# Cluster attention, experts and a max-of-three layer on one core: GpSimd's first copy placed later, the final layer's first group of rows reordered, the last store split

## The edit

Four things. GpSimd's identity fill of `w_gn` waits for the centroid blocks (`s_cblk`). For the final layer's first group of rows, ScalarE scales the gathered results (`first_scaled`) and VectorE adds them (`first_rows`) between the low parts of the first weights; the transpositions are ordered by row tile (`turn_first`), and fewer filler products run ahead of them (3 for 10). The first group's products go through weights 1, 2 and 3 for two column blocks each before the rest, and the low parts of the output weights follow after the second block's maximum; group 0 stands ahead of the loop, which runs over the groups 1 to 4. In the last group, the second row tile is computed in two halves of 256 columns, and the result leaves in three stores: row tile 0, then each half of row tile 1. The declarations of three semaphores and of `HALVED = DM // 2` are left out here.

```diff
@@ -589,14 +593,22 @@
                 sp.dma_start(f_raw[:, i % 3, :].rearrange("p (c n) -> p c n", n=w.shape[1]),
                              w.rearrange("(c p) n -> p c n", p=P)).then_inc(s_fraw[i % 3], 16)
             sp.sem_inc(s_ffree, 1)
-            with sp.Fori(0, GROUPS) as g:
+            with sp.Fori(0, GROUPS - 1) as g:
                 sp.wait_ge(s_fya, g + 1 + 1)
                 sp.wait_ge(s_fyd, g + 1 + 1)
                 sp.dma_start(out_pd[bass.ds(g, 1)].rearrange("a p t n -> p (a t) n"),
                              y_sb[:]).then_inc(s_fout, 16)
                 sp.wait_ge(s_fout, 16 * g + 16)
                 sp.sem_inc(s_ffree, 1)
+            sp.wait_ge(s_fya, GROUPS + 1)
+            sp.dma_start(out_pd[GROUPS - 1, :, 0], y_sb[:, 0]).then_inc(s_fout, 16)
+            sp.wait_ge(s_fyd, GROUPS + 1)
+            sp.dma_start(out_pd[GROUPS - 1, :, 1, 0:HALVED], y_sb[:, 1, 0:HALVED]).then_inc(s_flast[0], 16)
+            sp.wait_ge(s_fya, GROUPS + 2)
+            sp.dma_start(out_pd[GROUPS - 1, :, 1, HALVED:], y_sb[:, 1, HALVED:]).then_inc(s_flast[1], 16)
             sp.wait_ge(s_fout, 16 * GROUPS)
+            for half in range(2):
+                sp.wait_ge(s_flast[half], 16)
 
 
         @block.gpsimd
...
@@ -608,6 +620,7 @@
 
             pool.wait_ge(s_zero, 4)
             pool.wait_ge(s_ident, 16)
+            pool.wait_ge(s_cblk, 2)
             pool.tensor_tensor(w_gn[:, :, 0:P], ident.unsqueeze(1).to_broadcast([P, H // 2, P]),
                                zeros[:, 0:1].unsqueeze(2).to_broadcast([P, H // 2, P]), ALU.add).then_inc(s_fold, 1)
 
...
@@ -954,7 +967,16 @@
             for t in range(2):
                 pe.matmul(rows_bank(t), last_sel[:, t, :], y_sb[:, 0, :], start=True, stop=True).then_inc(s_lyp, 1)
             pe.wait_ge(s_fh, 2)
-            keep_clock(2, f_hi[0][:, 0:P], f_hi[0][:, 0:512], 10)
+            keep_clock(2, f_hi[0][:, 0:P], f_hi[0][:, 0:512], 3)
+
+            def turn_first():
+                for t in range(2):
+                    pe.wait_ge(s_comb, t + 1)
+                    for c in range(KC):
+                        mm = pe.transpose(xp_bank(c // 2)[:, (c % 2) * RT + t * P:(c % 2) * RT + (t + 1) * P],
+                                          y1[:, t, c * P:(c + 1) * P], ident)
+                        if t and c % 2:
+                            mm.then_inc(s_fxp, 1)
 
             def turn_combined(g):
                 pe.wait_ge(s_comb, 2 * g + 2)
...
@@ -965,29 +987,43 @@
                     if c % 2:
                         mm.then_inc(s_fxp, 1)
 
-            def last_layer(g, last):
+            def hidden(g, gc, i):
+                wh = f_hi[i][:].rearrange("p (c n) -> p c n", c=KC)
+                wl = f_lo[i][:].rearrange("p (c n) -> p c n", c=KC)
+                for kc in range(KC):
+                    mm = split_matmul(ffn_bank(gc, i)[:, 0:RT], wh[:, kc, gc * P:(gc + 1) * P],
+                                      wl[:, kc, gc * P:(gc + 1) * P],
+                                      xT_hi[:, kc, :], xT_lo[:, kc, :], kc == 0, kc == KC - 1)
+                return mm
+
+            def bank_free(g, gc):
+                pe.wait_ge(s_fc1, GC * g + gc + 1)
+                pe.wait_ge(s_fmx, GC * g + gc + 1)
+
+            def last_layer(g, last, first=False):
 
                 pe.wait_ge(s_fxh, 2 * g + 2)
                 pe.wait_ge(s_fxl, 2 * g + 2)
-                for gc in range(GC):
-
-                    pe.wait_ge(s_fc1, GC * g + gc + 1)
-                    pe.wait_ge(s_fmx, GC * g + gc + 1)
+                if first:
+                    pe.wait_ge(s_fya, 1)
+                    pe.wait_ge(s_fyd, 1)
+                    for i in range(3):
+                        pe.wait_ge(s_fh, 2 * i + 2)
+                        pe.wait_ge(s_fl, 2 * i + 2)
+                        for gc in range(2):
+                            if i == 0:
+                                bank_free(0, gc)
+                            mm = hidden(0, gc, i)
+                            if i == 2:
+                                mm.then_inc(s_fhp, 1)
+                for gc in range(2 if first else 0, GC):
+                    bank_free(g, gc)
                     for i in range(3):
                         if i == 2 and gc == 0:
                             pe.wait_ge(s_fya, g + 1)
                         if i == 2 and gc == 1:
                             pe.wait_ge(s_fyd, g + 1)
-                        if gc == 0:
-
-                            pe.wait_ge(s_fh, 2 * i + 2)
-                            pe.wait_ge(s_fl, 2 * i + 2)
-                        wh = f_hi[i][:].rearrange("p (c n) -> p c n", c=KC)
-                        wl = f_lo[i][:].rearrange("p (c n) -> p c n", c=KC)
-                        for kc in range(KC):
-                            mm = split_matmul(ffn_bank(gc, i)[:, 0:RT], wh[:, kc, gc * P:(gc + 1) * P],
-                                              wl[:, kc, gc * P:(gc + 1) * P],
-                                              xT_hi[:, kc, :], xT_lo[:, kc, :], kc == 0, kc == KC - 1)
+                        mm = hidden(g, gc, i)
                     mm.then_inc(s_fhp, 1)
                 if not last:
                     turn_combined(g + 1)
...
@@ -998,6 +1034,15 @@
                 for t in range(2):
 
                     pe.wait_ge(s_fmx, GC * g + GC + 1 + t)
+                    if t and last:
+                        for half in range(2):
+                            part = slice(half * HALVED, (half + 1) * HALVED)
+                            for gc in range(GC):
+                                mm = split_matmul(ffn_bank(1, 2 - half)[:, 0:HALVED], hT_hi[:, gc, P:2 * P],
+                                                  hT_lo[:, gc, P:2 * P], wh[:, gc, part], wl[:, gc, part],
+                                                  gc == 0, gc == GC - 1)
+                            mm.then_inc(s_fyp, 1)
+                        continue
                     for gc in range(GC):
                         if t == 0:
 
...
@@ -1008,9 +1053,10 @@
                                           gc == 0, gc == GC - 1)
                     mm.then_inc(s_fyp, 1)
 
-            turn_combined(0)
+            turn_first()
             keep_clock(2, f_hi[0][:, 0:P], f_hi[0][:, 0:512], 6)
-            with pe.Fori(0, GROUPS - 1) as g:
+            last_layer(0, False, True)
+            with pe.Fori(1, GROUPS - 1) as g:
                 last_layer(g, False)
             last_layer(GROUPS - 1, True)
 
...
@@ -1141,6 +1187,11 @@
                 act.wait_ge(s_fraw[i % 3], 16 * (i // 3 + 1))
                 act.copy(f_hi[i][:, at], f_raw[:, i % 3, at]).then_inc(s_fh, 1)
 
+            def first_scaled(t):
+                act.wait_ge(s_lgate, 1)
+                act.wait_ge(s_gat[t], 32)
+                act.activation(y1[:, t, :], y1[:, t, :], ACT.Copy, scale=first_gate[:, 0, t:t + 1]).then_inc(s_comb1, 1)
+
             def second_layer(k, last):
                 for c in range(4):
                     if not last:
...
@@ -1185,6 +1236,7 @@
                     act.wait_ge(s_split_d, 8 * TILES + 8)
                     ffn_high(0, 0)
                     ffn_high(0, 1)
+                    first_scaled(0)
                     ffn_high(1, 0)
                 else:
                     rows_high(k + 1, after)
...
@@ -1204,9 +1256,9 @@
             small(UNITS, 3 * UNITS, 10 * UNITS, 0)
 
 
+            first_scaled(1)
             ffn_high(1, 1)
             ffn_high(2, 0)
-            ffn_high(2, 1)
             act.sem_inc(s_fc1, 2)
             act.sem_inc(s_fya, 1)
 
...
@@ -1217,6 +1269,7 @@
                              xp_bank(half).rearrange("p (c r) -> p c r", c=2)).then_inc(s_fxh, 1)
 
             combined_high(0)
+            ffn_high(2, 1)
             ffn_high(3, 0)
             ffn_high(3, 1)
 
...
@@ -1233,6 +1286,9 @@
                 act.wait_ge(s_fyp, 2 * g + 1)
                 act.wait_ge(s_ffree, g + 1)
                 act.copy(y_sb[:, 0, :], ffn_y_bank(0)).then_inc(s_fya, 1)
+                if last:
+                    act.wait_ge(s_fyp, 2 * g + 3)
+                    act.copy(y_sb[:, 1, HALVED:], ffn_bank(1, 1)[:, 0:HALVED]).then_inc(s_fya, 1)
 
             with act.Fori(0, GROUPS - 1) as g:
                 last_layer(g, False)
...
@@ -1606,13 +1662,25 @@
                                       ALU.subtract).then_inc(s_hl, 1)
                 if last:
                     ffn_low(0, 0)
+                    first_rows(0)
                     ffn_low(0, 1)
-                    ffn_low(1, 0)
+                    first_rows(1)
                 else:
                     rows_low(k + 1, after)
                     split_low(k + 1, 2)
                     split_low(k + 1, 3)
                 second_layer(k, 1, last)
+
+            def first_rows(t):
+                dve.wait_ge(s_comb1, t + 1)
+                dve.wait_ge(s_lgate, 1)
```

(51 more changed lines are left out.)

## The computation

```
# attention: B=2, H=8, S=768, D=64; a query sees the keys of its own cluster (of 16)
q_assign = argmax(q_n @ c_n.T); k_assign = argmax(k_n @ c_n.T)
scores = where(q_assign == k_assign, q @ k.T / sqrt(D), -1e9)
x = softmax(scores) @ v                      # -> 1536 rows x 512

# experts: E=8, F=1024, the best two of each row
logits = x @ w_gate + log1p(exp(x @ w_noise)) * noise
out[row] += weight[row, k] * (relu(x[row] @ w1[e]) @ w2[e])      # for its two experts e

# final layer: 1536 rows, 512 -> 768 -> 512
h = maximum(maximum(x @ w1, x @ w2), x @ w3)
result = h @ w_out
```

## Where the time went without the edit

| what | value |
|---|---|
| median of 3 runs | 916.65 us (915.51 to 918.98) |
| the profiled execution: its time, its span | 917.96 us, 916.2 us |
| TensorE busy (products) | 881.3 us, 96% of the span |
| VectorE, ScalarE, GpSimd busy | 587.8, 491.8, 84.5 us |
| chain that ended last | PE 91%, DVE 5%, all else 4% |
| mean granted TensorE clock | 0.989 of full speed |
| final layer's first low part of weights starts on VectorE | 690.08 us |
| final layer's products from 703 us on, 128x256 | one every 0.12 us |
| the last group's second products, 128x512 | one every 0.227 us |
| loads of q or k, 192 KB, issue to landing | 2.5 and 2.9 us |

### Its profile

How to read it: one execution, slowest core, us unless ns; L and a number is a source line. 1 busy time by engine, 2 the same in 40 slices (tenths; PEclk the granted TensorE clock), 3 DMA queues, 4 the chain that set the end, 5 groups by cost and what they waited for, 6 DMA issues and landing times.

```text
span 916.2 us, 17197 instructions
## 1 busy us (share of the span) xinstructions
PE 881.3 (96%) x5859; PEld 766.5 (84%) x5859; DVE 587.8 (64%) x940; ACT 491.8 (54%) x856; POOL 84.5 (9%) x115
## 2 busy tenths in 40 slices
PE   7999999999997499999999999999998999999998
PEld 7777777777775488989989999898887999999997
DVE  4888888888886858658666676676758423323322
ACT  4887778778774457547465475564746211111111
POOL 1000000000000011011110110201103001011000
PEclk9999999999999789999999999999999999999999
DMA  5222322322310479769678686786775012022000
GB/s 126 62 61 68 79 60 69 83 55 69 77 44 18 163 254 352 280 227 307 214 259 273 229 299 234 246 297 222 243 293 173 11 59 69 0 69 69 0 24 24
DMA packets 121342, 131.86 MB, mean 144 GB/s; under 512 B 45024, under 2 KB 90336, under 8 KB 121312
## 3 DMA queue, kind: packets, MB, share of 16 engines
q1 hardware_dynamic: 114624, 108.92, 37.6%
q0 software_dynamic: 6688, 22.55, 7.0%
HBM read 110.74 MB, written 14.42 MB: 137 GB/s over the span
## 4 chain that ended last, share of the span: by engine, by line
PE 91%; DVE 5%; issue 1%; ACT 1%; DMA 1%; POOL 0%; SPq 0%; DVEq 0%; ACTq 0%; POOLq 0%
PE ps L855 20%; PE ps L857 20%; PE ps L856 20%; PE ps L805 7%; PE ps L788 7%; PE ps L752 4%; PE ps L754 3%; PE ps L717 2%; PE ps L728 2%; PE ps L848 1%; PE ps L714 1%; PE ps L736 1%; PE ps L910 1%; DVE ffn_w_lo L1567 1%; DMA x_in<-x,row_token 1%
## 5 line engine op out<-in xcount | busy, mean ns | idle before, releaser
L1548 DVE TENSOR_TENSOR w_lo<-raw,w_hi 128x1024 fp32r<-128x1024 f32 x152 | 182.7, 1223 | 71.8 <-ACT w_hi L1125 71.0
L1125 ACT CAST w_hi<-raw 128x1024 fp32r<-128x1024 f32 x152 | 156.2, 1051 | 49.9 <-PE ps L857 49.7
L855 PE MATMUL ps<-xT_hi,ffn_w_hi 128*128 128x256 f32 x432 | 122.5, 284 | 0.8 <-DVE xT_lo L1670 0.8
L857 PE MATMUL ps<-xT_hi,ffn_w_lo 128*128 128x256 f32 x432 | 122.4, 283 | 0.0
L856 PE MATMUL ps<-xT_lo,ffn_w_hi 128*128 128x256 f32 x432 | 122.4, 283 | 0.0
L1356 DVE TENSOR_REDUCE negmax<-ps 128x1 f32<-128x768 f32 x96 | 91.4, 953 | 34.7 <-PE ps L754 29.1
L855 PE MATMUL ps<-xT_hi,w_hi 128*128 128x256 f32 x384 | 110.3, 287 | 2.6 <-DVE xT_lo L1556 2.1
L856 PE MATMUL ps<-xT_lo,w_hi 128*128 128x256 f32 x384 | 110.0, 286 | 0.0
L857 PE MATMUL ps<-xT_hi,w_lo 128*128 128x256 f32 x384 | 110.0, 286 | 0.0
L855 PE MATMUL ps<-w_hi,hT_hi 128*128 128x512 f32 x248 | 98.3, 396 | 0.0
L857 PE MATMUL ps<-w_hi,hT_lo 128*128 128x512 f32 x248 | 96.8, 390 | 0.0
(11 more groups left out here) (215 smaller groups left out, 1612.1 us busy)
## 6 DMA issues: line engine op xcount, KB each, us to landing
raw<-in_moe_w SPq DMA_DIRECT2D x152, 512.0 KB, 4.7
expert_out<-y_sb POOLq DMA_DIRECT2D x12, 512.0 KB, 3.5
f_raw<-in_ffn_w SPq DMA_DIRECT2D x3, 1536.0 KB, 14.7
qk<-in_q SPq DMA_DIRECT2D x16, 192.0 KB, 2.5
qk<-in_k SPq DMA_DIRECT2D x16, 192.0 KB, 2.9
q_hl<-q_top SPq DMA_DIRECT2D x16, 192.0 KB, 2.5
k_top<-k_lh SPq DMA_DIRECT2D x16, 192.0 KB, 2.6
vals<-in_v SPq DMA_DIRECT2D x16, 192.0 KB, 2.7
```

What stands on the lines that cost most here:

```text
L855: pe.matmul(dst, a_hi, b_hi, start=first, stop=False)
L857: return pe.matmul(dst, a_lo, b_hi, start=False, stop=last)
L1125: act.copy(w_part(0, c), raw[:, c, :]).then_inc(s_split_a, 1)
L1548: dve.tensor_tensor(w_part(1, c), raw[:, c, :], w_part(0, c).bitcast(F32), ALU.subtract).then_inc(s_split_d, 1)
```

## Expected

The prediction took TensorE to bound the kernel, so only its waits and the time after its last product count. Terms 0.7 + 2.2 + 0.7 = 3.6 us off 916.65 gave 913.0 us, range 911.0 to 915.6.

## Measured

Run time went down by 0.64%.

The changed kernel took 910.67 us, median of four runs (909.87 to 910.84), against 916.24 us in four runs of the kernel before: a ratio of 0.9936, 95% interval 0.9918 to 0.9954. By the ratio that is 5.9 us less (4.2 to 7.5); the medians lie 5.6 us apart. The prediction was 913.0 us with a range of 911.0 to 915.6, so the time lies 0.3 us under the range.

What follows compares the result with a forecast made beforehand.

Steps and rivals of the forecast that it cites:

- 0.7 at the start: VectorE's chain to TensorE's first transposition: moving GpSimd's L611 saves some 0.8 us, less what q and k loads hold back.
- 2.2 at the entry of the final layer: Way into the final layer: sums made between low parts, so VectorE is done at 696.9 instead of 699.11 us.
- 0.7 at the end: After the last products: halved last copy saves 0.3 us, smaller store 0.6, narrower products give back 0.2; net 0.7.
- 5.8 us of products (48 at 0.12): Final layer's first group: products per low part with weights 1 and 2 first for both column blocks; no new wait.
- 0.3 from a copy of half the width: End: the last copy, 0.69 us, halves and saves 0.3 us.
- 0.6 from a smaller store: End: the 2.8 us store shrinks from 512 KB to 128 KB, saving perhaps 0.6 us, as an estimate.
- 0.2 for narrower products: End: 36 products at 0.12 us in place of 18 at 0.227 give back 0.2 us.
- the loads of q and k: Start: expected to hold back part of the some 0.8 us saved, so 0.7 us was taken.
- The rival that the prediction feared: Final layer's start: TensorE idles, its granted clock falls, half speed for a few microseconds, about 919 us; slower given 0.07.
- the gathered rows might come late to ScalarE: Before the final layer: ScalarE, scaling ahead of its last expert tile copy, waits for a late gather; part of the 919 us case.

## Review

### Why the prediction was too cautious: two of its three terms were too small

The prediction said 3.6 us less, as the sum of 0.7 at the start, 2.2 at the entry of the final layer and 0.7 at the end. The medians fell by 5.6 us, and the time came out 0.3 us under the range. The mechanism of each term was right; the failed steps are sizes: the end was taken at 0.7 us and is 1.56, and the entry at 2.2 and is 2.59.

**The main cause of the measured gain is the entry of the final layer**, 2.59 us by the traces: 8.41 us before and 5.82 after from the product with the selection matrix to the final layer's first product, 8.41 to 8.44 in all four traces with the old order, 5.82 in all three with the new one. With this part alone the kernel was timed at a ratio of 0.9973 (0.9958 to 0.9989), 2.5 us less. The prediction's reasoning, that VectorE makes the sums of the first rows between the low parts and then only waits for the selection product, is what happened: the last sums start 1.44 us after the selection product starts, in place of 3.68, which is 2.24 us, and 2.2 had been said. Missing was 0.35 us. In the change TensorE's first group is no longer inside a loop, and with only this moved in the kernel before the distance fell from 8.41 to 8.06 us. The prediction carried the 2.2 us on to the first product without a term for the loop. It also gave each low part of weights 5.8 us of products (48 at 0.12) to hide behind. One weight has 24 products ahead of the next, 2.9 us; 5.8 us is two weights' worth. That slip cost nothing, as the trace shows no wait of TensorE in the final layer after its first product.

**The end was mis-sized.** The term was 0.7: 0.3 from a copy of half the width, 0.6 from a smaller store, less 0.2 for narrower products. Measured were 0.32 (0.69 to 0.37 us), 1.1 (landing 2.8 to 1.7 us) and minus 0.23. Another 0.4 us went where no term stood: about 0.2 between the end of the last copy and the issue of its store (0.22 us before, 0.03 after) and about 0.2 between the landing and the end of the span (0.66 to 0.48 us). Before, the store stood in a loop, with an address worked out from the group's number; afterwards it does not. That this is the reason is argued and not shown. From the last copy's start to the end of the span it was 4.37 us and is 2.58. With this part alone the kernel had a ratio of 0.9981 (0.9967 to 0.9995), 1.7 us; the traces give 1.6. This is the largest missed step: 0.9 us too little. The Trainium skill, in "DMA: Bandwidth & Descriptors", section "Latency and other measured facts", speaks of a fixed cost of about 2 us for a transfer, most of it the round trip to the target memory. Here a quarter of the bytes still took 1.7 us in place of 2.8, so the trace agrees that most of the short store is not bytes, but the fixed part is smaller than 2 us: an estimate from these two landings, with the time a straight line in the bytes, puts it at 1.3 us.

**The start was right for the chain.** VectorE's 128x1 operation ran into GpSimd's fill and took 0.98 us; without the collision it takes 0.16. The prediction took 0.7 and the distance on the path fell by 0.81 (2.91 to 2.10 us); the loads of q and k held nothing back: TensorE's next products start 1.09 us after the transposition both times. The 0.81 holds for this pair of executions only. In five traces with GpSimd's fill in its old place VectorE's chain (from its first operation on the centroids to their transposition on TensorE) took 2.51, 2.62, 2.64, 2.91 and 2.96 us, depending on when the fill began, and 2.10 us in all three with the fill moved, so the edit is worth 0.41 to 0.86 us, 0.63 in the mean. The Trainium skill, "SBUF — State Buffer", section "Who interferes with whom", says that a VectorE instruction with two SBUF inputs and a GpSimd instruction that reads SBUF exclude each other for the whole instruction. The traces agree: in the four where the 128x1 operation was caught (0.58, 0.68, 0.98 and 1.02 us) it ends 0.02 us after GpSimd's fill, whenever it began.

These pieces make 0.81 + 2.59 + 1.56 less 0.11 for the first to last group: 4.85 us, or 4.7 with the mean of the start. Measured were 5.9 (4.2 to 7.5) for the change and 4.2 (2.7 to 5.9) for the change with one filler product less at the start. Both intervals hold 4.85, and the three parts timed alone sum to 1.5 + 2.5 + 1.7 = 5.7, each with more than 1 us of doubt either way. From the size of these pieces alone the time would be 911.4 us from 916.24, inside the predicted range. The last 0.7 us to the measured 910.67 is not tied to a cause, and it may be chance that the time fell outside the range: with one filler product less the change took 912.12 us.

**The prediction has no term for the scatter.** Over 35 runs the kernel before took 913.53 to 919.29 us. Two sources are visible. The first is the start: TensorE changes from the lower to the higher of its two levels at a point that moves from run to run, and all that follows moves with it. In the two profiled executions that alone made 2.45 of the 7.3 us between the spans. The second is the long stretch between the first score product and the selection product, which took 674.7 to 676.5 us over eight traces. With GpSimd's fill moved and nothing else the ratio was 0.9984 (0.9970 to 0.9997), 1.5 us (0.3 to 2.7), so the 3 us that the two traces seem to show at the start are not all the edit's. Whether a shorter idle time of TensorE before the centroids' transposition makes the early change likelier stays open: the kernel before with one filler product more had 0.9990 (0.9976 to 1.0005). The rival that the prediction feared, a fall of the clock because fewer filler products run before the final layer, did not come: TensorE's products there run every 0.12 us from the second on, at a granted clock of 1.00. That the gathered rows might come late to ScalarE did not happen either; it scaled them at 688.03 us, straight after its casts.

### What to carry to other kernels

Where one engine has to do both a long preparation and the step that everybody waits for, look for the operands of the last step: here they arrived 2.2 us before the engine turned to it. Entry into and exit from a loop, and addresses worked out in it, belong into the sum when they lie on the path; here a loop's entry on TensorE was 0.35 us. For the exit and the address that is only argued; the last store, split and written out, was worth 1.56 us where its bytes and its copy had been taken for 0.7. And before a difference between two traces is explained, compare the same instructions in stretches that the change leaves alone, such as the filler products here: what differs there may belong to the execution and not to the change, and only repeated timing of the part alone tells.

### What the runs showed of the hardware that was not expected

- At the start of the program the same sixteen 128x128 filler pieces took 2.03 us in some executions and 3.34 to 3.76 us in others, while the profile gave a granted clock of 1.00 for that stretch. Only the durations show which level TensorE was at: 421 ns a piece there and at a granted clock of 0.50 later on, 275 ns at 1.00. The Trainium skill, "TensorE: Matmul & The Clock Gate", section "Part 1: The HAM clock gate (the "warmup" mystery)", says that TensorE starts throttled, that activity releases it, and that the point of release differs from run to run; the traces agree, with the release anywhere from about 5 us to after 15 us in kernels whose start is the same or nearly so. The page puts the difference from run to run at half a microsecond either way; here it was far wider.
- The collision of a VectorE operation with GpSimd's 1.03 us fill cost 0.42 us to 0.86 us, by where in the fill it began (`cnorm` took 0.58, 0.68, 0.98 and 1.02 us in place of 0.16). It also caught an operation with one full input and a column of scalars (0.82 in place of 0.29 us).
- A store of 128 KB landed after 1.7 us, one of 256 KB after 2.0 us, one of 512 KB after 2.8 us.
- With the first group written ahead of TensorE's loop, and nothing else changed, the first product of the final layer came 0.35 us sooner after the selection product (one execution).
